# Three scratch stores asked for by ScalarE instead of SyncE

## The edit

The function that stores the three tiles is moved from SyncE's program to ScalarE's, with the same waits and the same semaphore. SyncE called it near the start of its part for the pair; ScalarE calls it in the same pair behind the copy of p5, ahead of the tanh of the sums.

```diff
             # SyncE
-            def store_w_out2(i):
-                kp, m = divmod(i, 2)
-                at0 = kp % 2 * 4 * P + m * 2 * P
-                rows = w2_dram[:, kp // 2, :, at0:at0 + 2 * P].rearrange("a p (s f) -> p a s f", s=2)
-                sp.wait_ge(w_out2_split, 3 * i + 1)
-                sp.dma_start(rows[:, 0:4, :, :], read(W2A[:, :, :, :])).then_inc(w_out2_out, 16)
-                sp.wait_ge(w_out2_split, 3 * i + 2)
-                sp.dma_start(rows[:, 4:6, :, :], read(W2B[:, :, :, :])).then_inc(w_out2_out, 16)
-                sp.wait_ge(w_out2_split, 3 * i + 3)
-                sp.dma_start(rows[:, 6:8, :, :], read(W2C[:, :, :, :])).then_inc(w_out2_out, 16)
...
                 if 1 <= b < B - 1:
                     if (p - PF) % 3 == 0:
                         load_w_out2((p - PF) // 3)
-                    if (p - PF) % 3 == 2:
-                        store_w_out2((p - PF) // 3)
...
             # ScalarE
+            def store_w_out2(i):
...
+                act.wait_ge(w_out2_split, 3 * i + 1)
+                act.dma_start(rows[:, 0:4, :, :], read(W2A[:, :, :, :])).then_inc(w_out2_out, 16)
+                act.wait_ge(w_out2_split, 3 * i + 2)
+                act.dma_start(rows[:, 4:6, :, :], read(W2B[:, :, :, :])).then_inc(w_out2_out, 16)
+                act.wait_ge(w_out2_split, 3 * i + 3)
+                act.dma_start(rows[:, 6:8, :, :], read(W2C[:, :, :, :])).then_inc(w_out2_out, 16)
...
                 copy_p5(p)
                 if 2 * p - 1 < FC:
                     high_w_out1(2 * p - 2)
+                if 1 <= b < B - 1 and (p - PF) % 3 == 2:
+                    store_w_out2((p - PF) // 3)
                 if b == 0 and q == 4:
                     exp2(2)
```

More of the change, by code:

```diff
@@ L1356, in high_w_out1 @@
                 nc.scalar.copy(WR[:, i % RING, 0, :], WR_RAW[:, i % RING, 1, :]).then_inc(w_out1_high, 1)
+            def store_w_out2(i):
+                kp, m = divmod(i, 2)
+                at0 = kp % 2 * 4 * P + m * 2 * P
+                rows = w2_dram[:, kp // 2, :, at0:at0 + 2 * P].rearrange("a p (s f) -> p a s f", s=2)
+                act.wait_ge(w_out2_split, 3 * i + 1)
[4 more added lines that the diff above has]
+                act.dma_start(rows[:, 6:8, :, :], read(W2C[:, :, :, :])).then_inc(w_out2_out, 16)
             def norm1(n):
```

## The computation

```python
def reference(q, k, v, p, moe_w_in, moe_w_out, moe2_w_in, moe2_w_out, s, b):
    packed = softmax_attention(p, k, v)          # 8 batches x 8 heads, 32 packed queries
    a = softmax_attention(q, packed, packed)     # 576 tokens per batch, head size 64
    x = a as (4608 tokens, 512)
    h = x @ moe_w_in                             # 512 -> 2048, first MoE
    x = (h - tanh(h)) @ moe_w_out                # 2048 -> 512
    h = x @ moe2_w_in                            # second MoE
    r = maximum(h, 0)
    return (s * r * r + b) @ moe2_w_out
```

## Baseline

| what | value |
|---|---|
| median of 3 runs | 1385.58 us (1384.75 to 1385.73) |
| the profiled execution | 1385.45 us, span 1383.6 us |
| busy, share of the span | PE 99%, PEld 81%, DVE 73%, ACT 53%, POOL 12% |
| granted TensorE clock | 1.0 |
| chain that ended last | PE 95%, DVE 2%, DMA 1%, ACT 0% |
| DMA queue of SyncE (q1) | 340.24 MB, 74.8% of 16 engines |
| DMA queue of ScalarE (q10) | 0.59 MB, 0.1% |

### One profiled run, no edit

How to read it: one execution, slowest core, us unless ns; L and a number is a source line. 1 busy time by engine, 2 the same in 40 slices (tenths; PEclk the granted TensorE clock), 3 DMA queues, 4 the chain that set the end, 5 groups by cost and what they waited for, 6 DMA issues and landing times.

```text
span 1383.6 us, 23247 instructions
## 1 busy us (share of the span) xinstructions
PE 1372.9 (99%) x8232; PEld 1123.6 (81%) x8232; DVE 1007.5 (73%) x1782; ACT 727.8 (53%) x1463; POOL 162.7 (12%) x212
## 2 busy tenths in 40 slices
PE   8999999999999999999999999999999999999999
PEld 6777877778787878788899888888888888888887
DVE  7888878787887879776567557855598457845665
ACT  4776666666666665665322334743365334733354
POOL 1123332223332233000000000000000000000000
PEclk9999999999999999999999999999999999999999
DMA  9879889898889876859789757675577557665355
GB/s 367 278 273 313 272 255 283 271 279 277 258 269 259 277 227 225 284 160 336 261 299 345 268 190 251 220 235 188 194 272 234 194 203 267 204 224 198 101 188 195
DMA packets 133457, 342.30 MB, mean 247 GB/s; under 512 B 27104, under 2 KB 63072, under 8 KB 123360
## 3 DMA queue, kind: packets, MB, share of 16 engines
q1 hardware_dynamic: 133200, 340.24, 74.8%
q10 hardware_dynamic: 144, 0.59, 0.1%
HBM read 277.87 MB, written 62.91 MB: 246 GB/s over the span
## 4 chain that ended last, share of the span: by engine, by line
PE 95%; DVE 2%; DMA 1%; ACT 0%; issue 0%; SPq 0%; DVEq 0%; ACTq 0%
PE banks L375 12%; PE banks L376 11%; PE banks L377 11%; PE banks L1035 7%; PE banks L1070 7%; PE banks L1068 7%; PE banks L1034 7%; PE banks L1036 7%; PE banks L1069 7%; PE banks L1142 4%; PE banks L1144 4%; PE banks L1143 4%; PE banks L873 2%; PE banks L854 1%; PE banks L830 1%; DMA w_out_ring<-w_out_parts_scratch 1%
## 5 line engine op out<-in xcount | busy, mean ns | idle before, releaser
L375 PE MATMUL banks<-g_high,w_out_ring 128*128 128x512 f32 x640 | 259.1, 405 | 0.7 <-DMA w_out_ring<-w_out_parts_scratch 0.7
L376 PE MATMUL banks<-g_low,w_out_ring 128*128 128x512 f32 x640 | 251.6, 393 | 0.0
L377 PE MATMUL banks<-g_high,w_out_ring 128*128 128x512 f32 x640 | 249.8, 390 | 0.0
L1034 PE MATMUL banks<-x_operands_wide,w_in_first 128*128 128x512 f32 x448 | 174.3, 389 | 0.0
L1035 PE MATMUL banks<-x_operands_wide,w_in_first 128*128 128x512 f32 x448 | 174.3, 389 | 0.0
L1036 PE MATMUL banks<-x_operands_wide,w_in_first 128*128 128x512 f32 x448 | 174.3, 389 | 0.0
L1068 PE MATMUL banks<-g_high,w_out_ring 128*128 128x512 f32 x448 | 174.3, 389 | 0.0
L1069 PE MATMUL banks<-g_low,w_out_ring 128*128 128x512 f32 x448 | 174.3, 389 | 0.0
L1070 PE MATMUL banks<-g_high,w_out_ring 128*128 128x512 f32 x448 | 174.3, 389 | 0.0
L375 PEld LDWEIGHTS banks<-g_high,w_out_ring 128*128 128x128 f32 x640 | 120.0, 188 | 48.6 <-issue 31.9
L377 PEld LDWEIGHTS banks<-g_high,w_out_ring 128*128 128x128 f32 x640 | 120.3, 188 | 27.5
(11 more groups left out here) (260 smaller groups left out, 2703.9 us busy)
## 6 DMA issues: line engine op xcount, KB each, us to landing
w_out_ring<-w_out_parts_scratch SPq DMA_DIRECT2D x128, 512.0 KB, 5.1
w_out_ring<-w_out_operands_scratch SPq DMA_DIRECT2D x128, 512.0 KB, 3.7
w_in_ring<-w_in SPq DMA_DIRECT2D x32, 1024.0 KB, 7.9
w_in_first<-w_in_operands_scratch SPq DMA_DIRECT2D x30, 1024.0 KB, 5.0
w_in_first<-w_in_operands_scratch SPq DMA_DIRECT2D x30, 768.0 KB, 4.2
qT<-q_T SPq DMA_DIRECT2D x16, 576.0 KB, 8.1
x1T_scratch<-out_store SPq DMA_DIRECT2D x9, 1024.0 KB, 7.5
v_rows<-v_rows SPq DMA_DIRECT2D x8, 1024.0 KB, 8.0
```

Of the source, the lines that this page charges most:

```text
L375: nc.tensor.matmul(out, high, rhigh, start=first, stop=False)
L376: nc.tensor.matmul(out, high, rlow, start=False, stop=False)
L377: return nc.tensor.matmul(out, low, rhigh, start=False, stop=last)
L1034: nc.tensor.matmul(out, high, xh, start=j in (0, 3) and kp == 0, stop=False, skip_group_check=True)
```

## On the chip

Slower: a run takes 0.94% more time than it did.

The changed kernel took 1398.28 us (median of 6 runs, 1396.24 to 1403.98) beside 1385.65 us for the kernel before, a ratio of 1.0094 with a 95% interval of 1.008 to 1.0109. The prediction was 1386.3 us and its range ended at 1390.0.

What follows compares the result with a forecast made beforehand. The prediction took TensorE as the bound between about 100 and 560 us. Nothing for eight pairs and 0.1 to 0.2 us for each of eight tighter ones, about 1 us in all, gave 1386.3 us, range 1384.2 to 1390.0 us.

Steps and rivals of the forecast that it cites:

- where the hold-up would act: Between about 100 and 560 us: what counts is whether ScalarE's 1.7 us of issues per store pair reach TensorE.
- SyncE's part buys nothing: SyncE is freed of some 28 us, buying almost nothing: no TensorE wait there names a DMA; the weight ring has four slots.
- the even pairs: Eight pairs: idle 1.03 us before the tanh of the sums and 0.68 us before m operands absorb the issue; nothing counted.
- the step on the odd pairs: Eight pairs: 0.28 us idle before the last tanh, 2.72 us before the next first copy; 0.1 to 0.2 us each.
- the size of the issue: Three issues moved to ScalarE in every third pair, sixteen times: 0.48 + 0.55 + 0.70 = 1.7 us by the medians.
- The strongest case against it: Longer issues or a wait for the split pass 0.3 to 0.5 us per hold-up through VectorE to TensorE: 5 to 8 us, 1392 us.
- GpSimd's split: Expected ready before ScalarE comes, by trace order; ScalarE waiting there for it was an alternative within the 1392 us case.
- A rival that fell: Experiments' theory B: stores on a second queue collide with SyncE's transfers or free tiles at another time, wherever ScalarE asks.

## Afterwards

### Why the prediction was wrong

**The main cause.** The kernel lost 12.6 us because ScalarE spends 1.2 to 3.1 us on asking for three stores just ahead of the tanh of the sums, and in six of the sixteen pairs concerned TensorE waits for work that stands behind that tanh. These six pairs, measured from one copy of p5 to the next, became 10.0 us longer in all, of the 10.8 us that the profiled execution lost. With the stores put on ScalarE in the eight odd pairs alone the kernel took 1398.19 us, as with the whole change; with them in the eight even pairs alone 1386.48 us, as before. With no store moved and ScalarE held up for 2.75 us at the same place in all sixteen it took 1401.40 us. The median lost some 2 us more than the profiled execution; that goes with a slightly lower granted clock in half of the runs, told at the end.

**Right: where the hold-up would act, and that SyncE's part buys nothing.** The prediction said that freeing SyncE would change nothing and that the question was whether ScalarE's time reaches TensorE. SyncE's waiting for ring slots grew from 348.4 to 404.0 us, by more than the 28 us of issues it was freed of (waits of SyncE's queue, before and after: total, times, longest us):

```profile
SPq L507 <- PE banks L377: 348.4, 116, 5.4
SPq L494 <- PE banks L377: 404.0, 122, 7.5
```

The Trainium skill, page "DMA: Bandwidth & Descriptors", section "Issuing engines are not separate DMA queues", says that issuing from several engines saves only the time that a sequencer takes to issue. Here it saved SyncE those 28 us, and they were worth nothing, as SyncE was waiting for TensorE anyway. Beyond that the stores landed sooner, the first of the three 6.8 us after it was asked for (median) where it had taken 8.9; this bought no time either.

**Right: the even pairs.** The prediction counted nothing for eight pairs, because ScalarE had idle time ahead of the tanh and again ahead of the next round of operands. The eight even pairs grew by -0.6 us in all, under hold-ups of 1.3 to 3.1 us. There was more room than the 1.7 us it had read: hold-ups of 3.06 and 3.09 us made their pairs 0.38 and 0.26 us longer. That the count held under issues so much longer than forecast was partly luck.

**Wrong: the step on the odd pairs.** The prediction read 0.28 us of idle time before the last tanh and 2.72 us before the next pair's first copy, concluded that these swallow the rest, and counted 0.1 to 0.2 us for each odd pair. The eight grew by 10.0 us, 1.25 us each on average. What it read was a pair in the last batch but one, which has no packed queries of a later batch left to prepare and asks for no store itself; its ScalarE is idle after the last tanh. In a store pair with the same place in an earlier batch (q = 5, with q the pair's place in its batch, 0 to 7), ScalarE goes from the last tanh straight to copying transposed probabilities, and TensorE's second set of transposes follows them. Before the change (timeline):

```profile
384.32 0.41 ACT L1453 ACTIVATE tanh<-banks 128x288 f32<-128x288 f32 x1 [0.28 <-PE banks L1144]
...
385.03 0.58 ACT L1303 COPY probs1T<-banks 128x512 f32<-128x512 f32 x1
385.82 0.59 PEld L838 LDWEIGHTS banks<-identity,probs 128*128 128x128 f32 x4
```

After it, the same pair, 5.4 us later on the clock at its beginning:

```profile
389.49 0.65 ACTq L1352 DMA_DIRECT2D w_out_operands_scratch<-w_out_s_s  x1
...
391.89 0.40 ACT L1449 ACTIVATE tanh<-banks 128x288 f32<-128x288 f32 x1
392.34 0.58 ACT L1288 COPY probs1T<-banks 128x512 f32<-128x512 f32 x1
392.97 0.42 PEld L823 LDWEIGHTS banks<-identity,probs 128*128 128x128 f32 x4 [1.79 <-ACT probs1T L1288]
```

Before, TensorE loads its weights 0.2 us after the copy ends without having waited for it; after, it has waited 1.79 us for it. In three kinds of odd pair TensorE soon wants something from behind the tanh: with q = 1 VectorE's transpose of the scores, with q = 5 these copies, with q = 7 ScalarE's packed rows or the next batch's operands from probs2T. With q = 3 it next waits for the first copy of the next pair, as the prediction had it. These two pairs were held for 1.18 and 1.61 us and grew by nothing; when ScalarE was held for 2.75 us there without a store, each grew by 1.0 us. So they too had a limit, of some 1.7 us, and the change stayed below it. In the tight pairs what the prediction took as idle time "before the next pair" lies behind TensorE's wait, not ahead of it: idle time helps only if it comes before the thing that is waited for.

**Wrong: the size of the issue.** The prediction took 1.7 us for three issues, from SyncE's medians. On ScalarE the first lasted 0.37 us each time, but the second 0.52 to 2.25 us and the third 0.54 to 1.53 us; with the gaps ScalarE was held up 34.4 us in all, 2.15 us for each of sixteen. The long ones fell mostly into the pairs that were tight: 2.6 to 2.9 us in five of the six. The six tight pairs had a slack of 0.5 to 1.2 us, and what a hold-up lasts beyond it counts in full: the pair shown above grew by 1.57 us when held for 2.64, and by 0.78 when held for 1.83 in the run with stores on ScalarE in the odd pairs alone. Why one issue of 256 KB lasts four times as long as another is not shown. (The sum of the prediction is also a little off: 0.8 to 1.6 us on 1385.58 us make 1386.4 to 1387.2, not 1386.3; nothing hangs on that.)

**The strongest case against it was the right one, and too small.** It named longer issues that pass through VectorE to TensorE, at 5 to 8 us and 1392 us. The way was this one; it also goes through ScalarE's own later copies. That ScalarE waited for GpSimd's split, which it named as the alternative, isn't so: in all sixteen pairs the last split had ended 1.4 to 5.4 us before ScalarE's first issue.

**A rival that fell.** That the stores on a second queue disturb SyncE's transfers would have made half of the stores cost half, and a mere hold-up nothing; the even half cost 0.03%, and the hold-up without stores 1.08%.

**What stays open.** 2.2 us of growth lie in pairs that ask for no store, most of it in two with q = 7, two pairs behind a store pair with q = 5 (0.54 and 0.87 us). In each of the two TensorE waits once for VectorE's part of probs2T, 0.93 and 1.05 us. They grew as well when ScalarE was only held up (0.70 and 0.94), so they belong to the hold-up, but by which chain it reaches them two pairs later is not shown.

### What to carry to other kernels

Asking for a DMA is work in the program of the engine that asks: here it took 1.2 to 3.1 us for three stores, and everything behind it on that engine, and on the engines that wait for it, comes that much later, unless idle time lies between. Before moving an issue to a compute engine, follow what stands behind the place in that engine's program in each kind of iteration, up to TensorE's next wait, and take the slack from the tightest kind that really occurs, not from the iteration that happens to be on the screen. If an engine that only issues, like SyncE here, waits for slots anyway, there is nothing to be won by relieving it.

### What the runs showed of the hardware

The duration of an issue isn't a constant of its size. On ScalarE a 256 KB store took 0.52 to 2.25 us to be asked for, and the 512 KB store ahead of it 0.37 us each time.

An idle TensorE can cost more than the wait. When ScalarE asked for all stores at the end of the pair, TensorE waited in one pair for 3.50 us and then ran with a mean granted clock of 0.59 in the next 4 us, that is partly at the lower of its two levels, 1.2 instead of 2.4 GHz; a matmul of 288 columns took 0.43 us there instead of 0.29. The pair became 4.50 us longer. Busy time of the engines by stretch in that run (stretch, length, busy and count of PE, PEld, DVE, ACT, POOL, then granted clock, DMA share, GB/s):

```profile
273.00:278.00 5.00, 2.10 (x10) 1.17 (x8) 1.44 (x3) 1.74 (x4) 0.00 (x0) 1.00 0.57 166
278.00:282.00 4.00, 3.79 (x15) 3.50 (x16) 1.84 (x3) 2.34 (x7) 0.00 (x0) 0.59 1.16 198
282.00:285.00 3.00, 3.00 (x30) 2.17 (x28) 1.68 (x5) 1.87 (x5) 0.00 (x0) 0.98 0.90 357
```

The length of one wait doesn't decide it: in the changed kernel's trace the clock stayed at 1.00 behind waits of 2.51 and 2.81 us, while with ScalarE held up and no store moved it was 0.74 in the six us behind a wait of 2.14 us.

The runs of the changed kernel spread for what may be the same reason: three with a granted clock of 1.000 took 1396.2 to 1396.8 us, three with 0.996 to 0.999 took 1399.7 to 1404.0 us. That is argued from the means of whole runs, and where in them the clock fell is not shown.

The Trainium skill, page "TensorE: Matmul & The Clock Gate", section "Part 1: The HAM clock gate (the "warmup" mystery)", says that an idle array falls to half of its clock; the stretch at 0.59 behind the wait of 3.50 us agrees.
